# Trading the token halves of a Strassen-like down product, and moving two low parts and the operand preparation

**Profile.** How to read it: one execution, slowest core, us unless ns; L and a number is a source line. 1 busy time by engine, 2 the same in 40 slices (tenths; PEclk the granted TensorE clock), 3 DMA queues, 4 the chain that set the end, 5 groups by cost and what they waited for, 6 DMA issues and landing times.

```text
span 1811.3 us, 24259 instructions
## 1 busy us (share of the span) xinstructions
PE 1720.5 (95%) x8227; PEld 1388.2 (77%) x8227; DVE 1211.5 (67%) x1604; ACT 879.3 (49%) x1399; POOL 966.4 (53%) x826
## 2 busy tenths in 40 slices
PE   7797999999998999989998999999999999999999
PEld 6676787878886787767776787888878787888787
DVE  5445677777768667767768676868686867665611
ACT  5564566547655566544345344534354345434311
POOL 3447655765458544676748653755285538533200
PEclk9898999999999999999999999999999999999999
DMA  9999899699977998689787855575557555755662
GB/s 310 354 324 293 312 325 305 221 325 349 306 261 237 379 323 297 216 282 337 247 285 229 308 190 185 189 276 183 183 183 276 185 191 201 249 194 196 219 229 95
DMA packets 273242, 464.03 MB, mean 256 GB/s; under 512 B 13408, under 2 KB 179296, under 8 KB 271968
## 3 DMA queue, kind: packets, MB, share of 16 engines
q1 hardware_dynamic: 273120, 462.48, 75.4%
HBM read 368.05 MB, written 94.37 MB: 255 GB/s over the span
## 4 chain that ended last, share of the span: by engine, by line
PE 69%; DVE 10%; DMA 6%; issue 5%; POOL 4%; SPq 3%; ACT 2%; DVEq 0%; ACTq 0%; POOLq 0%
PE up_b L649 18%; PE up_e L649 11%; PE up_a L649 11%; PE dn_b L680 9%; PE dn_e L680 6%; PE dn_a L680 5%; DMA prep_raw<-wu_in 3%; DVE h_lo L876 2%; PE up_a L690 2%; PE up_e L690 2%; DMA prep_raw<-wd_in 2%; DVE acc L892 2%; PE att L585 2%; PE att L604 1%; DVE h_odd L853 1%
## 5 line engine op out<-in xcount | busy, mean ns | idle before, releaser
L649 PE MATMUL up_b<-x_hi,wu 128*128 128x512 f32 x1152 | 412.1, 398 | 38.0 <-DVE h_even L842 14.1
L649 PEld LDWEIGHTS up_b<-x_hi,wu 128*128 128x128 f32 x1152 | 218.1, 189 | 98.3 <-DVE h_even L842 21.5
L649 PE MATMUL up_a<-x_hi,wu 128*128 128x512 f32 x768 | 270.4, 393 | 2.6 <-DMA wu<-wu_kept 2.6
L649 PE MATMUL up_e<-x_hi,wu 128*128 128x512 f32 x768 | 271.0, 393 | 1.5 <-POOL x_lo L1340 1.5
L892 DVE TENSOR_TENSOR acc<-dn_b,acc 128x512 f32<-128x512 f32 x256 | 175.2, 684 | 128.9 <-PE dn_b L680 128.5
L649 PE MATMUL up_b<-x_lo,wu 128*128 128x512 f32 x576 | 226.8, 394 | 0.0
L680 PE MATMUL dn_b<-h_hi,wd 128*128 128x512 f32 x576 | 226.7, 394 | 0.1
L892 DVE TENSOR_TENSOR acc<-dn_e,acc 128x512 f32<-128x512 f32 x176 | 120.5, 685 | 133.0 <-PE dn_e L680 132.6
L1364 POOL TENSOR_TENSOR h_lo<-h_even,h_hi 128x512 fp32r<-128x512 f32 x48 | 67.9, 1415 | 259.1 <-ACT h_hi L1137 259.1
L1345 POOL TENSOR_TENSOR h_even<-gate,h_even 128x512 f32<-128x512 f32 x96 | 136.2, 1430 | 79.4 <-DVE h_even L847 68.3
L649 PEld LDWEIGHTS up_a<-x_hi,wu 128*128 128x128 f32 x768 | 146.1, 190 | 33.9 <-DMA wu<-wu_kept 3.1
(11 more groups left out here) (192 smaller groups left out, 3699.8 us busy)
## 6 DMA issues: line engine op xcount, KB each, us to landing
wu<-wu_kept SPq DMA_DIRECT2D x96, 1024.0 KB, 6.4
wu<-wu_kept SPq DMA_DIRECT2D x96, 768.0 KB, 8.1
wd<-wd_kept SPq DMA_DIRECT2D x108, 512.0 KB, 5.3
wu_kept<-prep SPq DMA_DIRECT2D x72, 512.0 KB, 5.1
wd<-wd_kept SPq DMA_DIRECT2D x96, 384.0 KB, 6.7
prep_raw<-wu_in SPq DMA_DIRECT2D x72, 256.0 KB, 7.6
wd_kept<-prep SPq DMA_DIRECT2D x36, 512.0 KB, 4.5
kp<-k_in SPq DMA_DIRECT2D x30, 512.0 KB, 5.9
```

Of the source, the lines that this page charges most:

```text
L649: mm = pe.matmul(up_ps[BANK_OF[i]][:, :], wu[:, slot, c, W_AT[i], wp, :], (x_hi, x_lo)[xp][:, i, c, :], start=OPENS[i] and c == 0 and z == ...
```

**Starting point.**

| | before |
|---|---|
| time, median of 3 (lowest to highest) | 1809.15 us (1806.88 to 1809.23) |
| the profiled execution: its time, its span | 1813.12 us, 1811.3 us |
| TensorE matmuls busy in the span | 1720.5 us, 95% |
| VectorE (DVE), ScalarE (ACT), GpSimd (POOL) busy | 67%, 49%, 53% |
| granted TensorE clock, mean | 0.984 |
| TensorE matmuls busy, 1044 to 1218 us (no preparation) | 170.9 of 174 us |
| TensorE matmuls busy, 697 to 871 us (preparation runs) | 158.7 of 174 us |
| TensorE's waits at the pair ends, 560 to 600, 780 to 820, 980 to 1020 us | 8.2, 8.1, 8.2 us |
| the same at the pair end in 1160 to 1200 us | 1.2 us |

**Task.**

```python
def _moe_ref(x, w_gate, w_val, w_out):
    g = x @ w_gate
    silu = g * (1.0 / (1.0 + np.exp(-g)))
    val = x @ w_val
    return (silu * val @ w_out).astype(np.float32)

def _moe2_ref(x, w_gate, w_val, w_out, rms_g):
    rms = np.sqrt(np.mean(x * x, axis=-1, keepdims=True) + 1e-06)
    xn = x / rms * rms_g
    ...                     # the same with xn
```

**Change tried.** The token halves of the down product's input trade places: where the sums of h began with value half 1 they begin with half 0, and `gather` adds each product to the other half's sum. With that the product that DVE makes (`h_22`, now `h_12`) stands behind S1 and S2 instead of ahead of them, and S3 and S4 on POOL are made later. The low parts of S4 and 22 go to steps 5 and 6 instead of 2 and 3 of the block. `PREP_AT` leaves out the first block and the last two of the second and third pair, and the last two of the fourth, and goes on into the fifth pair's first eight blocks.

```diff
-H_HI = {"11": 1, "12": 2, "S1": 3, "S2": 4, "S4": 5, "S3": 6, "22": 7}
+H_HI = {"11": 1, "S1": 2, "S2": 3, "12": 4, "S3": 5, "S4": 6, "22": 7}
...
-PREP_AT.update({FC + m: (36 + 2 * m, 36 + 2 * m + 1) for m in range(36)})
+PREP_BLOCKS = [n for q, fs in ((1, range(1, 10)), (2, range(1, 10)), (3, range(10)), (4, range(8))) for n in (FC * q + f for f in fs)]
+PREP_AT.update({n: (36 + 2 * m, 36 + 2 * m + 1) for m, n in enumerate(PREP_BLOCKS)})
...
             def h_s1(g):
-                dve.wait_ge(h_dve, g + 1)
-                dve.wait_ge(h_pool, 3 * g + 2)
+                dve.wait_ge(h_pool, 3 * g + 3)
...
-                dve.tensor_tensor(h_sum[:, 1, :], h_buf(2 * g, 1), h_buf(2 * g + 1, 1), ALU.add).then_inc(h_sum_dve, 1)
+                dve.tensor_tensor(h_sum[:, 1, :], h_buf(2 * g, 0), h_buf(2 * g + 1, 0), ALU.add).then_inc(h_sum_dve, 1)
...
-            t, dc, of = {1: (1, 1, 2), 2: (0, 1, 1), 3: (0, 0, 0), 4: (1, 1, 1), 5: (0, 1, 2), 6: (1, 0, 1)}[j]
+            t, dc, of = {1: (0, 1, 2), 2: (1, 1, 1), 3: (1, 0, 0), 4: (0, 1, 1), 5: (1, 1, 2), 6: (0, 0, 1)}[j]
... DVE, the loop over blocks
                     if h_now and i == 0:
-                        h_22(g)
                         h_s1(g)
                         h_s2(g)
+                        h_12(g)
...
                     if h_now and i == 2:
                         split_h_lo(g, "12")
+                    if h_now and i == 5:
                         split_h_lo(g, "S4")
-                    if h_now and i == 3:
+                    if h_now and i == 6:
                         split_h_lo(g, "22")
... ACT, the loop over blocks
                     if h_now and i == 0:
-                        split_h_hi(g, "12")
                         split_h_hi(g, "S1")
                     if h_now and i == 1:
                         split_h_hi(g, "S2")
+                        split_h_hi(g, "12")
                     if h_now and i == 2:
-                        split_h_hi(g, "S4")
                         split_h_hi(g, "S3")
                     if h_now and i == 3:
+                        split_h_hi(g, "S4")
                         split_h_hi(g, "22")
... POOL, S4
                 pool.wait_ge(h_sum_dve, 2 * g + 2)
-                pool.wait_ge(h_pool, 3 * g + 3)
+                pool.wait_ge(h_dve, g + 1)
... POOL, the loop over blocks
                     if h_now and i == 0:
+                        h_s3(g)
+                    if h_now and i == 1:
                         h_s4(g)
-                    if h_now and i == 1:
+                    if h_now and i == 2:
                         split_h_lo(g, "S3")
...
                     if i == 6:
                         product(n, 0)
-                        if n % 2:
-                            h_s3(g + 1)
```

More of the change, by code:

```diff
@@ L847, in val1, with h_12 @@
                 dve.tensor_tensor(h_buf(n, 0), up_ps[2][:, :], h_buf(n, 0), ALU.add).then_inc(val1_done, 1)
-            def h_22(g):
+            def h_12(g):
                 n = 2 * g + 1
@@ L865, in h_s2 @@
                     dve.wait_ge(dn_done, 7 * (2 * g - 1) + 3)
-                dve.tensor_tensor(h_sum[:, 2, :], h_sum[:, 1, :], h_buf(2 * g, 0), ALU.subtract).then_inc(h_sum_dve, 1)
+                dve.tensor_tensor(h_sum[:, 2, :], h_sum[:, 1, :], h_buf(2 * g, 1), ALU.subtract).then_inc(h_sum_dve, 1)
             def split_h_lo(g, name):
                 j = H_STEP.index(name)
-                of = {"12": h_buf(2 * g + 1, 0), "22": h_buf(2 * g + 1, 1)}.get(name, h_sum[:, j, :])
+                of = {"12": h_buf(2 * g + 1, 1), "22": h_buf(2 * g + 1, 0)}.get(name, h_sum[:, j, :])
                 dve.wait_ge(h_hi_done, 7 * g + H_HI[name])
@@ L1123, in split_h_hi @@
                 j = H_STEP.index(name)
-                of = {"11": h_buf(2 * g, 0), "12": h_buf(2 * g + 1, 0), "22": h_buf(2 * g + 1, 1)}.get(name, h_sum[:, j, :])
+                of = {"11": h_buf(2 * g, 1), "12": h_buf(2 * g + 1, 1), "22": h_buf(2 * g + 1, 0)}.get(name, h_sum[:, j, :])
                 if name == "11":
-                    act.wait_ge(h_pool, 3 * g + 1)
+                    act.wait_ge(h_pool, 3 * g + 2)
                 elif name == "12":
+                    act.wait_ge(h_dve, g + 1)
+                elif name == "22":
                     act.wait_ge(h_pool, 3 * g + 3)
-                elif name == "22":
-                    act.wait_ge(h_dve, g + 1)
                 elif name in ("S1", "S2"):
@@ L1255, in _ @@
             g = BLOCKS // 2 - 1
-            split_h_hi(g, "12")
             split_h_hi(g, "S1")
             split_h_hi(g, "S2")
+            split_h_hi(g, "12")
             for f in range(FC):
                 if f == 0:
+                    split_h_hi(g, "S3")
                     split_h_hi(g, "S4")
-                    split_h_hi(g, "S3")
                 if f < 2:
@@ L1350, in h_s3 @@
                     pool.wait_ge(dn_done, 7 * (2 * g - 1) + 5)
-                pool.tensor_tensor(h_sum[:, 4, :], h_buf(2 * g, 0), h_buf(2 * g, 1), ALU.subtract).then_inc(h_sum_pool, 1)
+                pool.tensor_tensor(h_sum[:, 4, :], h_buf(2 * g, 1), h_buf(2 * g, 0), ALU.subtract).then_inc(h_sum_pool, 1)
             def h_s4(g):
                 pool.wait_ge(h_sum_dve, 2 * g + 2)
-                pool.wait_ge(h_pool, 3 * g + 3)
+                pool.wait_ge(h_dve, g + 1)
                 if g:
                     pool.wait_ge(dn_done, 7 * (2 * g - 1) + 6)
-                pool.tensor_tensor(h_sum[:, 5, :], h_buf(2 * g + 1, 0), h_sum[:, 2, :], ALU.subtract).then_inc(h_sum_pool, 1)
+                pool.tensor_tensor(h_sum[:, 5, :], h_buf(2 * g + 1, 1), h_sum[:, 2, :], ALU.subtract).then_inc(h_sum_pool, 1)
             def split_h_lo(g, name):
                 j = H_STEP.index(name)
-                of = h_buf(2 * g, 0) if name == "11" else h_sum[:, 4, :]
+                of = h_buf(2 * g, 1) if name == "11" else h_sum[:, 4, :]
                 pool.wait_ge(h_hi_done, 7 * g + H_HI[name])
```

**Estimate beforehand.** TensorE was taken to bound the loop, with only its short waits to win. Pair ends 21, `val2` 10 and S1 1, less 2 for the fifth pair, gave 30 us less: 1779 us, range 1766 to 1796.

**Effect.** Run time went down by 1.7%.

| | before | after |
|---|---|---|
| time, median of 4 runs (lowest to highest) | 1808.63 us (1806.88 to 1809.23) | 1777.78 us (1777.13 to 1778.9) |
| ratio, 95% interval | | 0.9831 [0.9816, 0.9846] |
| span of the profiled execution | 1811.3 us | 1777.1 us |
| TensorE matmuls busy | 1720.5 us | 1710.4 us |
| TensorE's waits, whole span, summed | 86.4 us | 62.4 us |

The span fell by 34.2 us, the median by 30.9 us: the profiled execution before took 1813.1 us, 4.5 us above its median, the one after 1778.9 us, 1.1 us above. Waits give 86.4 - 62.4 = 24.0 us of the 34.2, of which 22.4 lie in the loop; the matmuls themselves, the same 8227, give 1720.5 - 1710.4 = 10.1 us.

A forecast was written before the change was run, and what follows sets the result against it.

The forecast's parts named there:

- nothing but these waits could be won: Whole loop: matmuls, additions and copies stay the same in number, so only TensorE's 52.2 us of reachable waits can shrink.
- The preparation: Three pair ends, about 8.2 us of TensorE waits each: keeping preparation away saves three times 7 us, 21 us.
- less 2 in the fifth pair: Preparation now runs beside the RMS norm there: priced at 2 us lost, from the fourth pair's waits beside both.
- The clean pair end taken as the measure: Pair end at 1160 to 1200 us, without preparation: its 1.2 us of waits was set against 8.2 us elsewhere.
- The later low parts: Before the last up product: `val2` no longer behind two low parts of h in DVE's queue, 10 of 14 us saved.
- the prediction's way to a slower kernel: Down product: S4 and 22 low parts late in each of 48 block pairs, 0.9 us each, 43 us; time 1822 us.
- The trade of the halves: S1 no longer needs DVE's product, which still runs ahead of its low part: remaining low-part waits shrink 1 us or so.

**Why the prediction was right in its sum and wrong in two of its terms.**

The forecast was 1779 us (1766 to 1796); 1777.8 us were measured, 30.9 us less than before. The bound was read rightly, and most of the gain lies in TensorE's short waits; that nothing but these waits could be won was wrong, as the matmuls got 10.1 us shorter too. The main cause is three separate orderings of the queues of ACT, DVE and POOL, each measured by itself: the preparation kept from the pair ends, 10.2 us when made alone; two low parts of h put behind `val2`, 9.8 us alone (20.6 us together); and POOL's sums and low part of h one step later, which takes the kernel with both from 1788.9 to 1780.7 us and, undone alone in the changed kernel, costs 7 to 9 us (1786.8 us; 7 by the ratios).

**The preparation: 21 us at the pair ends less 2 in the fifth pair were forecast, 10.2 came when it was moved alone.** The mechanism was right, both terms mis-sized. The clean pair end taken as the measure, at 1160 to 1200 us with 1.2 us of waits, was of a pair with no preparation in it at all; an end free of preparation only in its last blocks was there to be read too, near 376 us, where TensorE stood 3.5 us for S1's low part. In the trace before, 360 to 400 us:

```profile
PE dn_e L680 <- DVE h_lo L876: 3.5, 1, 3.5
```

With the list moved alone the three ends showed 3.3 to 3.5 us. That makes 3 x (8.2 - 3.4) = 14 us, not 21: with the first two waits gone, the third, for S1's low part, doubled. The fifth pair was priced at 2 us, by the fourth pair, which has preparation and RMS norm together; the wait for `val2` rose from 14.1 to 20.3 us over the span, 6 us. The fourth pair's row before, 810 to 950 us, shows 8.0 us, and the fifth pair had 1.7, so the 6 us stood there to be read:

```profile
PE up_b L649 <- DVE h_even L842: 8.0, 4, 2.3
```

Moved last, with the other two parts there, the list brings more: without it the changed kernel takes 1793.5 us, some 13 us by the ratios (0.9905 against 0.9831). TensorE's wait for `val2` in the fifth pair, 8.0 us with the list alone, is 1.0 us there in the changed kernel.

What held the ends up was as forecast: with only the pieces begun in a pair's last block moved, the wait for ACT's copy went, that for POOL's low part of x fell to 0.9 us, and the kernel took 1799.6 us, as with the whole list. In the trace before, ACT stands for such a piece's load just ahead of two of the splits of x. Its waits, 975 to 995 us:

```profile
ACT prep L1066 <- DMA prep_raw<-wd_in: 3.7, 1, 3.7
```

and its timeline there:

```profile
984.59 0.63 ACT L1066 ACTIVATE prep<-prep_raw 128x512 fp32r<-128x512 f32 x1 [3.71 <-DMA prep_raw<-wd_in]
985.13 1.04 ACT L1082 ACTIVATE x_hi<-kp 128x1024 fp32r<-128x1024 f32 x1
...
987.50 0.59 ACT L1093 ACTIVATE up_b<-up_a 128x512 f32<-128x512 f32 x1
```

ACT's queue is fixed by the program, so this wait is handed on to all behind it, here to the seeding copy (L1093), for which TensorE stood 3.82 us until 988.13 us.

**The later low parts: 10 us were forecast, 9.8 came. The size agrees by luck in part.** TensorE's wait for `val2` fell from 14.1 to 1.3 us by them alone, as forecast. The sum left out two things that nearly cancel. Waits for low parts of h rose from 14.2 to 22.2 us; 5.9 us of that are new waits of a second down product (`dn_b`), the prediction's way to a slower kernel in small: the low parts come late at some block pairs (7 waits, 1.1 us at most), not at all 48. And the wait for POOL's low part of x fell from 10.4 to 2.2 us, in part because TensorE stood longer for S1's low part just ahead of it (at one of the three pair ends 3.9 us, before 1.7).

**The trade of the halves: 1 us was forecast, some 9 came.** The step that failed: that a trade whose product still runs ahead of S1's low part in DVE's queue can gain no more than 1 us. DVE's queue was looked at, POOL's was not. On DVE the order is indeed worth nothing: with the product ahead of S1 and S2 again the kernel takes 1778.9 us. The gain is a by-product on POOL, where S3, S4 and S3's low part moved one step back: that order alone carries 7 to 8 us. In the timelines a sum of x slips into 1.7 us in which POOL had stood idle, the low part of x at the pair end starts 2.2 us sooner, and TensorE's wait there falls from 3.4 to 1.6 us. That the order carries the gain is measured both ways; that it does so by this slip is read from one pair end. What is left to the halves that trade places is 1 to 3 us, which the intervals don't tell from nothing.

**What was not in the sum at all: the clock.** Behind most of the longer waits in the trace before, TensorE's matmuls ran slowly for some 3 us. At the pair end near 990 us before, behind 3.8 us of waiting, they started 0.42 to 0.43 us apart where 0.23 us is usual:

```profile
990.01 0.63 PE L649 MATMUL up_b<-x_lo,wu 128*128 128x512 f32 x1
990.43 0.63 PE L649 MATMUL up_b<-x_hi,wu 128*128 128x512 f32 x1
990.86 0.63 PE L680 MATMUL dn_a<-h_hi,wd 128*128 128x512 f32 x1
...
997.00 0.40 PE L649 MATMUL up_b<-x_hi,wu 128*128 128x512 f32 x1
997.23 0.39 PE L680 MATMUL dn_b<-h_hi,wd 128*128 128x512 f32 x1
```

The granted clock of the stretches 560 to 610, 775 to 825 and 965 to 1015 us was 0.93, 0.93 and 0.97; after, 560 to 600 and 760 to 800 us are at 1.00. The same matmuls are 10.1 us shorter in all (1720.5 against 1710.4 us), which is put down to this: one minus the granted clock, summed over stretches of 5 us from 175 us on, comes to 15.4 us before and 3.4 us after, an upper estimate, since it counts time in which TensorE waited. The clock was not tried by itself. The Trainium skill, "TensorE: Matmul & The Clock Gate", section "Wait — 56ns, not 53.3ns?", gives 426.7 and 215.7 ns between matmuls of 512 columns at the two levels of the clock, 1.2 and 2.4 GHz; the trace agrees with the first and shows some 227 ns for the second.

So the sum came out right by luck. Run by run, the preparation brought 10.2 us where 19 were forecast, and the trade some 9 where 1 was. In the two traces, 22.4 us of waits went from the loop, where 30 were forecast, and the shorter matmuls, 10.1 us, were not in the sum.

**What to carry to other kernels.**

In a kernel of fixed queues, a move changes every queue that it touches: go through each of them around the place where the bound engine waits, and ask what slips into idle time there, not only what the move was about. A clean stretch is a measure for a disturbed one only if it is clean in the same way; take the nearest, not the best. Waits that follow each other at one place hide one another: take the first away, and the next may grow. Where TensorE waits for several microseconds at once, read the granted clock behind the wait and add the slow matmuls to its price.

**What the runs showed of the hardware that was not expected.**

Waits of different lengths cost differently. In the kernel with the preparation moved and the low parts later, but no trade, waits of 3.4 us at the pair ends went with a granted clock of 0.96 over 560 to 600 and 760 to 800 us; with POOL's order added, waits of 1.57 us at the same places left it at 1.00:

```profile
760.00:800.00 40.00, 36.56 (x154) 29.63 (x154) 32.73 (x32) 20.27 (x32) 31.87 (x20) 0.96 0.73 257
```

```profile
760.00:800.00 40.00, 38.13 (x168) 30.84 (x167) 29.52 (x35) 16.96 (x29) 31.23 (x24) 1.00 0.84 299
```

(Busy time by stretch, without and with: stretch, its length, then busy us and instructions of TensorE's matmuls and weight loads, DVE, ACT and POOL, granted clock, DMA share, GB/s.) A clock of 0.96 over 40 us is an estimate of 1.6 us on top of the 1.9 us less of waiting. Length alone did not decide: in the trace before, waits of 2.74 and 2.71 us for the low part of x, ending at 592.0 and 800.3 us, had matmuls 0.42 to 0.43 us apart behind them, while after one of 2.70 us, ending at 1002.8 us, they were 0.23 us apart.

DVE's subtraction of two tiles in SBUF, 128x512, took 0.68 us alone and, while POOL worked, up to 1.81 us before and 2.90 us after, while `gather` and `val2`, with one input in PSUM, stayed at 0.67 to 0.69 us beside it. After the change the low parts of h from sums take 1130 ns on average, 918 before; whether that gave part of the gain back was not tried. The Trainium skill, "SBUF — State Buffer", section "Who interferes with whom", says that a DVE instruction with two SBUF inputs contends with a GpSimd instruction that reads SBUF, and that one with at most one does not; the trace agrees.
